# Linear attention and two mixtures: q and k rotated in two halves of time, gate weights loaded earlier, clears moved to GpSimd, logits in two products

**Trace summary.** The page is one execution under the profiler, slowest core; times in us unless marked ns, Lnnn a source line. Parts: engine busy times, 40 slices in busy tenths (PEclk is TensorE's granted clock), DMA queues, the critical chain, the costliest instruction groups (busy, mean ns, idle before and its releaser), DMA issues.

```text
span 2838.1 us, 49980 instructions
## 1 busy us (share of the span) xinstructions
PE 2438.2 (86%) x22049; PEld 2156.3 (76%) x22049; DVE 1605.0 (57%) x2435; ACT 916.1 (32%) x1485; POOL 248.9 (9%) x196
## 2 busy tenths in 40 slices
PE   1365546555769999999999999999999999999999
PEld 1354545444758888869999999999999999999998
DVE  7888898888659888853334333333333333333333
ACT  2244324432359888831111111111111111111111
POOL 0000000000026666600000000000000000000000
PEclk8565656666679999999999999999999999999999
DMA  1002210221150000010000000000000000000001
GB/s 48 32 36 60 61 27 36 82 61 38 28 189 17 1 1 1 1 45 23 23 2 21 23 23 1 23 23 2 22 23 23 1 23 23 2 22 23 0 12 56
DMA packets 62280, 82.03 MB, mean 29 GB/s; under 512 B 27504, under 2 KB 44144, under 8 KB 62064
## 3 DMA queue, kind: packets, MB, share of 16 engines
q1 hardware_dynamic: 62064, 78.83, 8.6%
HBM read 64.67 MB, written 14.16 MB: 28 GB/s over the span
## 4 chain that ended last, share of the span: by engine, by line
PE 71%; ACT 1%; DVE 1%; issue 1%; DMA 1%; POOL 0%; SPq 0%; ACTq 0%; DVEq 0%
PE bank L806 23%; PE bank L808 23%; PE bank L807 23%; PE bank L356 0%; PE bank L369 0%; PE bank L392 0%; DMA Wg<-in_moe_w_gate 0%; POOL gl L942 0%; DVE KQ L423 0%; PE bank L407 0%; PE bank L382 0%; DMA entry<-in_moe_w_out 0%; PE bank L308 0%; PE bank L409 0%; ACT x_rest L890 0%
## 5 line engine op out<-in xcount | busy, mean ns | idle before, releaser
L1172 ACT ACTIVATE Hh<-bank 128x512 fp32r<-128x512 f32 x384 | 229.5, 598 | 1310.2 <-PE bank L808 1310.2
L1120 DVE SCALAR_TENSOR_TENSOR Hl<-bank,Hh 128x512 fp32r<-128x512 f32 x384 | 265.4, 691 | 522.3 <-ACT Hh L1172 521.9
L806 PE MATMUL bank<-W2h,Hh 128*128 128x384 f32 x1536 | 514.3, 335 | 0.0
L808 PE MATMUL bank<-W2h,Hl 128*128 128x384 f32 x1536 | 514.1, 335 | 0.0
L807 PE MATMUL bank<-W2l,Hh 128*128 128x384 f32 x1536 | 513.6, 334 | 0.0
L1136 DVE SCALAR_TENSOR_TENSOR acc<-bank,Pw,acc 128x384 f32<-128x384 f32 x336 | 207.7, 618 | 412.9 <-PE bank L808 412.0
L808 PE MATMUL bank<-x_rest,W1l 128*128 128x512 f32 x960 | 374.8, 390 | 0.0
L807 PE MATMUL bank<-x_rest,W1h 128*128 128x512 f32 x960 | 374.6, 390 | 0.0
L806 PE MATMUL bank<-x_rest,W1h 128*128 128x512 f32 x960 | 373.9, 389 | 0.0
L806 PEld LDWEIGHTS bank<-W2h,Hh 128*128 128x128 f32 x1536 | 288.4, 188 | 3.1
L807 PEld LDWEIGHTS bank<-W2l,Hh 128*128 128x128 f32 x1536 | 288.4, 188 | 3.1
(11 more groups left out here) (165 smaller groups left out, 3638.7 us busy)
## 6 DMA issues: line engine op xcount, KB each, us to landing
entry<-in_moe_w SPq DMA_DIRECT2D x32, 768.0 KB, 6.0
x_rest<-x_store SPq DMA_DIRECT2D x10, 768.0 KB, 8.4
entry<-in_a_re SPq DMA_DIRECT2D x8, 576.0 KB, 3.9
entry<-in_a_im SPq DMA_DIRECT2D x8, 576.0 KB, 4.9
entry<-in_q SPq DMA_DIRECT2D x8, 576.0 KB, 5.9
K<-in_k SPq DMA_DIRECT2D x8, 576.0 KB, 6.8
Vs<-in_v SPq DMA_DIRECT2D x8, 576.0 KB, 6.2
x_store<-yh SPq DMA_DIRECT2D x16, 288.0 KB, 3.4
```

Of the source, the lines that this page charges most:

```text
L806: pe.matmul(out, ah, bh, start=first, stop=False)
L808: return pe.matmul(out, al, bh, start=False, stop=last)
L1120: ve.scalar_tensor_tensor(out=Hl[hb][:, f, :], in0=bank[f][:, :], scalar=0.0, in1=Hh[hb][:, f, :].bitcast(F32), op0=ALU.max, op1=ALU.subtr ...
L1172: ac.activation(Hh[hb][:, f, :], bank[f][:, :], ACT.Relu).then_inc(A.sem, A.tick("hidden_high", u, n, f))
```

**Timings so far.**

| what | us |
|---|---|
| median of 3 runs | 2836.62 (2835.92 to 2837.68) |
| the profiled execution's own time | 2839.42 |
| its span | 2838.1 |
| busy in the span: TensorE, VectorE, ScalarE, GpSimd | 2438.2, 1605.0, 916.1, 248.9 |
| attention (to the first feed-forward matmul) | 0 to 791 |
| of 270 to 360, about one unit of 90: VectorE, TensorE, ScalarE busy | 79.04, 52.31, 33.18 |
| TensorE busy of 1330 to 2838 (experts) | 1503.87 |
| first load of a_im: issued, issue to landing | 3.07, 6.9 |

**Task.**

```python
def attn(q, k, v, a_re, a_im):                 # 4 x 8 heads, 768 steps, 48 channels
    mag = np.sqrt(a_re * a_re + a_im * a_im)
    scale = np.minimum(mag, 0.999) / (mag + 1e-06)
    a_re_n, a_im_n = a_re * scale, a_im * scale
    for t in range(S):                          # complex state, one 48 x 48 matrix a head
        new_re = ar * S_re - ai * S_im          # ar, ai: a_re_n, a_im_n at t
        new_im = ar * S_im + ai * S_re
        S_re, S_im = new_re + kv, new_im        # kv: outer product of k and v at t
        y[:, :, t] = np.einsum('bhd,bhde->bhe', q[:, :, t], S_re)

def moe(x, w_in, w_out, a, b):                  # x: 3072 tokens x 384, 2048 hidden
    h = x @ w_in
    P = a[0] + a[1] * h + a[2] * h**2 + a[3] * h**3
    Q = 1.0 + np.abs(b[0]) * np.abs(h) + np.abs(b[1]) * h**2
    return (P / (Q + 1e-06)) @ w_out

def moe2(x, w_gate, w1, w2):                    # 8 experts, 1024 hidden
    logits = x @ w_gate                         # 3072 x 8
    P = np.exp(logits - logits.max())           # then 8 rounds of row and column scaling
    for e in range(8):
        out += P[:, e:e + 1] * (np.maximum(x @ w1[e], 0.0) @ w2[e])
```

**Patch.**

- q and k are rotated in two halves of 12 steps: VectorE makes the running product, q and k of the first half, then of the second. TensorE transposes and ScalarE copies 3 groups at a time in the same order. One multiply writes both parts of the complex product. `WEAVE_NATURAL` has other steps, and the idle steps inside `natural` are fewer.
- At the start GpSimd clears the block buffers and `AT`; VectorE clears 2 PSUM banks instead of 8, and ScalarE no longer waits for the clears before its first squares.
- The gate weights are loaded during attention. In the feed-forward stage the tiles of x are loaded after the weight pieces, with one semaphore a tile.
- The high and low part of the gate weights lie side by side as 16 columns, so that a logit tile takes two products a step (by x high and by x low) where it took three; the parts are added in the turn of the logits, by a matmul with `fold`. This adds the product of the low parts.
- The first expert's weights are loaded when VectorE is done with the feed-forward stage rather than all engines; ScalarE splits them after the first logit tile instead of the fourth.

```diff
-WEAVE_NATURAL = (2, 1, 1, 2, 2, 3, 3, 4, 4, 4, 3, 2, 1)
+WEAVE_NATURAL = (2, 1, 1, 2, 2, 4, 5, 6, 2, 3, 2, 1)
...
-    L_x, L_tile = count("x_stored", 16), count("x_tile_loaded", 16)
+    L_x = count("x_stored", 16)
+    L_tile = [count(f"x_tile{n}_loaded", 16) for n in range(NTT)]
...
-    Wg, Wg_h, Wg_l = (sb(ctx, n, [P, KD, E], t) for n, t in (("Wg", F32), ("Wg_h", F32R), ("Wg_l", F32R)))
+    Wg = sb(ctx, "Wg", [P, KD, E])
+    Wg_hl = sb(ctx, "Wg_hl", [P, KD, 2, E], F32R)
+    fold = sb(ctx, "fold", [2 * E, E])
     neg_a = [small[:, i:i + 1] for i in range(4)]
...
+    ve.tensor_tensor(fold[:, :], ident[0:2 * E, 0:E], ident[0:2 * E, E:2 * E], ALU.add).then_inc(V.sem, V.tick())
     ve.memset(ones[:, :], 1.0).then_inc(V.sem, V.tick())
...
-    ve.tensor_scalar(small[:, 0:4], small[:, 0:4], -1.0, None, ALU.mult).then_inc(V.sem, V.tick())
+    ve.tensor_scalar(small[:, 0:4], small[:, 0:4], -1.0, None, ALU.mult).then_inc(V.sem, V.tick("constants"))
...
-        GROUPS = [(name, i) for name in ("decay", "q", "k") for i in range(6)]
+        GROUPS = [("decay", i) for i in range(6)] + [(name, 3 * part + i) for part in range(2) for name in ("q", "k") for i in range(3)]
...
-                for _ in range(6):
-                    yield
-                for name in ("q", "k"):
-                    pe.wait_ge(V.sem, V.at(name + "_turned", u))
-                    for i in range(6):
-                        turn(u, name, i)
-                        if i % 3 == 2:
-                            yield
+                for _ in range(3):
+                    yield
+                for part in range(2):
+                    for name in ("q", "k"):
+                        pe.wait_ge(V.sem, V.at(name + "_turned", u, part))
+                        for i in range(3):
+                            turn(u, name, 3 * part + i)
+                        yield
+                    if part == 0:
+                        yield
+                        yield
 
             def unit(u):
...
-                tt(g4(w0), g4(re), over_group(0), ALU.mult)
-                tt(g4(w2), g4(im), over_group(1), ALU.mult)
-                yield
-                tt(g4(w1), g4(im), over_group(0), ALU.mult)
-                tt(g4(w3), g4(re), over_group(1), ALU.mult)
-                settle()
-                yield
-                tt(re, w0, w2, ALU.subtract)
-                tt(im, w1, w3, ALU.add)
-                ve.memset(PG[:, 0, 0, :], 1.0).then_inc(V.sem, V.tick())
-                ve.memset(PG[:, 1, 0, :], 0.0).then_inc(V.sem, V.tick())
-                settle()
-                yield
-                ve.wait_ge(L_qk.sem, L_qk.at("q and k", u))
-                tt(QP[:, :, 0, :], nat(Q), nat(re), ALU.mult)
-                tt(QP[:, :, 1, :], nat(Q), nat(im), ALU.mult, "q_turned", u)
-                yield
-                tt(KP[:, :, 0, :], nat(K[:, :]), nat(re), ALU.mult)
-                tt(KP[:, :, 1, :], nat(K[:, :]), nat(im), ALU.mult, "k_turned", u)
-                yield
+                for part in range(2):
+                    gs, cols = slice(part * NGRP // 2, (part + 1) * NGRP // 2), slice(part * NAT // 2, (part + 1) * NAT // 2)
+                    ts = slice(part * SEG // 2, (part + 1) * SEG // 2)
+                    tt(g4(w0)[:, gs], g4(re)[:, gs], over_group(0)[:, gs], ALU.mult)
+                    tt(g4(w2)[:, gs], g4(im)[:, gs], over_group(1)[:, gs], ALU.mult)
+                    tt(g4(w1)[:, gs], g4(im)[:, gs], over_group(0)[:, gs], ALU.mult)
+                    tt(g4(w3)[:, gs], g4(re)[:, gs], over_group(1)[:, gs], ALU.mult)
+                    settle()
+                    yield
+                    tt(re[:, cols], w0[:, cols], w2[:, cols], ALU.subtract)
+                    tt(im[:, cols], w1[:, cols], w3[:, cols], ALU.add)
+                    if part:
+                        ve.memset(PG[:, 0, 0, :], 1.0).then_inc(V.sem, V.tick())
+                        ve.memset(PG[:, 1, 0, :], 0.0).then_inc(V.sem, V.tick())
+                    settle()
+                    ve.wait_ge(L_qk.sem, L_qk.at("q and k", u))
+                    rotation = C[:, :, cols].rearrange("p c (t d) -> p t c d", d=HD)
+                    tt(QP[:, ts], nat(Q)[:, ts].unsqueeze(2).broadcast_to([P, SEG // 2, 2, HD]), rotation, ALU.mult, "q_turned", u, part)
+                    yield
+                    tt(KP[:, ts], nat(K[:, :])[:, ts].unsqueeze(2).broadcast_to([P, SEG // 2, 2, HD]), rotation, ALU.mult, "k_turned", u, part)
+                    yield
 
...
 
-            for b in blk:
-                ve.memset(b[:, :, :], 0.0).then_inc(V.sem, V.tick())
-            ve.memset(AT[:, :, :], 0.0).then_inc(V.sem, V.tick())
-            for bk in bank:
+            for bk in bank[5:7]:
...
+            ve.wait_ge(G.sem, G.at("blocks_cleared"))
...
+                if u == 0:
+                    ac.wait_ge(V.sem, V.at("constants"))
...
-                for _ in range(4 + 1 + len(DIST) + 6):
-                    yield
-                for name in ("q", "k"):
-                    for i in range(6):
-                        take_turned(u, name, i)
-                        if i % 3 == 2:
-                            yield
+                for _ in range(4 + 1 + len(DIST) + 4):
+                    yield
+                for part in range(2):
+                    for name in ("q", "k"):
+                        for i in range(3):
+                            take_turned(u, name, 3 * part + i)
+                        yield
+                    if part == 0:
+                        yield
 
...
+            ac.wait_ge(G.sem, G.at("blocks_cleared"))
...
+        def gpsimd_attention():
+            for b in blk:
+                po.memset(b[:, :, :], 0.0).then_inc(G.sem, G.tick())
+            po.memset(AT[:, :, :], 0.0).then_inc(G.sem, G.tick("blocks_cleared"))
 
...
+                    sp.dma_start(Wg[:, :, :], io["moe2_w_gate"].rearrange("(k p) e -> p k e", p=P)).then_inc(L_wg.sem, L_wg.tick("w_gate"))
                 if u + 1 < NU:
...
+                    sp.wait_ge(V.sem, V.at("k_turned", u + 1, 1))
                 if u + 2 < NU:
...
-        ac.wait_ge(V.sem, V.at("cleared"))
         pe.wait_ge(V.sem, V.at("cleared"))
-        po.wait_ge(V.sem, V.at("cleared"))
         tensor_attention()
         vector_attention()
         scalar_attention()
+        gpsimd_attention()
         sync_attention()
...
-                        pe.wait_ge(L_tile.sem, L_tile.at("x tile", tile))
+                        pe.wait_ge(L_tile[tile].sem, L_tile[tile].at("x tile", tile))
...
+            ve.tensor_tensor(Wg_hl[:, :, 1, :], Wg[:, :, :], Wg_hl[:, :, 0, :].bitcast(F32), ALU.subtract).then_inc(V.sem, V.tick("gate_low"))
...
+            ac.copy(Wg_hl[:, :, 0, :], Wg[:, :, :]).then_inc(A.sem, A.tick("gate_high"))
...
                 sp.wait_ge(c.sem, c.at("attention"))
-            for n in range(1, 4):
-                load_x(n)
             for j in range(2 * N_PIECE - 2):
                 sp.wait_ge(V.sem, V.at("split", j))
                 load_piece(j + 2)
-                if j in (2, 4):
-                    load_x(3 + j // 2)
-                if j == 1:
-                    sp.dma_start(Wg[:, :, :], io["moe2_w_gate"].rearrange("(k p) e -> p k e", p=P)).then_inc(L_wg.sem, L_wg.tick("w_gate"))
+            for n in range(1, NTT):
+                load_x(n)
...
+        lgT = acc[0:2 * E, 0:n_lg, :].rearrange("e n d -> e (n d)")
...
+                    for i in range(2):
+                        ins = pe.matmul(bank[n][0:2 * E, :], Wg_hl[:, k, :, :].rearrange("p c e -> p (c e)"), x_tile(n)[:, i, k, :],
+                                        start=k + i == 0, stop=k + i == KD)
                 ins.then_inc(T.sem, T.tick("logits", n))
             pe.wait_ge(A.sem, A.at("logits", NTT - 1))
             for n in range(NT):
-                ins = pe.matmul(bank[7][:, n * E:(n + 1) * E], lgT[:, n * P:(n + 1) * P], ident[0:E, 0:E],
-                                is_transpose=True, start=True, stop=True)
+                ins = pe.matmul(bank[7][:, n * E:(n + 1) * E], lgT[:, n * P:(n + 1) * P], fold[:, :], start=True, stop=True)
             ins.then_inc(T.sem, T.tick("logits_turned"))
...
-                ac.copy(lgT[:, n * TT:(n + 1) * TT], bank[n][0:E, :]).then_inc(A.sem, A.tick("logits", n))
-                if n == NTT // 2:
+                if n == 1:
                     split(0)
+                ac.copy(lgT[:, n * TT:(n + 1) * TT], bank[n][0:2 * E, :]).then_inc(A.sem, A.tick("logits", n))
...
                     sp.wait_ge(A.sem, A.at("expert_split", u - 1))
                     sp.wait_ge(V.sem, V.at("expert_split", u - 1))
+                else:
+                    sp.wait_ge(V.sem, V.at("g", NF - 1))
                 e, half = divmod(u, 2)
...
                 sp.dma_start(out_v[:, n * PT:(n + 1) * PT, :], acc[:, n * PT:(n + 1) * PT, :]).then_inc(L_out.sem, L_out.tick("out"))
             sp.wait_ge(L_out.sem, L_out.at("out"))
 
-        for c in (T, V, A, G):
```

(18 more changed lines are left out.)

**Estimate beforehand.** VectorE was taken to bound attention units (79 of 90 us busy), TensorE the experts, which stay unchanged. Gains at start, units, entry and logits, 7.5 + 3.5 + 15 + 12 + 4 = 42 us, give 2795 us, between 2778 and 2813.

**After the run.** Change in run time: -1.8%.

The changed kernel takes 2784.99 us (median of 4, 2783.04 to 2786.75) against 2836.56 us (median of 4): ratio 0.9821, 95% interval 0.9809 to 0.9834. That is 51.6 us faster.

What follows compares the result with a forecast made beforehand.

Steps and rivals of the forecast that it cites:

- Start: Kernel start: ScalarE, freed of waiting for VectorE's clears, begins its first squares at about 10 us instead of 17.5; 7.5 us less.
- halves in the first preparation: First preparation: most of the first six ScalarE copies run beside the second half's rotation; about 3.5 us less.
- Steady units: Overlapped attention units: halves transposed earlier cut VectorE's 4.9 us wait for large blocks by 2.5; seven units, 15 us; least certain.
- Entry to feed-forward: Seam after attention: TensorE idles 16.7 us because ScalarE waits for gate weights landing after x; loading changes save 12 us.
- Logits: Logit tiles before the experts: six matmuls a tile instead of nine; six tiles give 4 us if the first expert's split is ready.
- The slower outcome: Attention units: in-order queues wait for one another, 5 us more in each of seven; about 2845 us, chance of slower 0.02.

**Why the forecast of 42 us came near the 51.6 us measured, with one wrong reason in its largest term.**

**Main cause.** The largest part of the gain, 29 us, lies in the overlapped attention units, and it comes from the new steps of the weave, not from the halves. With q and k rotated whole again but the new steps kept, the kernel took 2785.3 us against 2785.0 for the change; with the old steps as well, 2814.3. In the old weave VectorE made an operand for TensorE's small transpose and wanted the result as its next work, inside one step, while TensorE was still in earlier work: 2.45 us of idle VectorE in six of seven units, 0.85 in the other, and 0.6 in each at a second such place, 19.8 us in all. With two step ends moved to fall between making and use, and all else of the old steps kept, the kernel took 2792.9 us, 21.4 less than 2814.3. The rest, about 8 us, goes with the other new steps, in which the running product and q are made one step earlier: VectorE's wait for TensorE's large blocks was 35.3 us with the old steps and 22.2 with the new, rotation whole in both. That these blocks then stand less behind the transposes of q and k is likely, but no run shows it by itself.

**Start: 7.5 us expected from ScalarE no longer waiting for the clears, and 3.5 from halves in the first preparation.** Right in size: 7.7 and 2.9. The first squares start at 9.83 us, when a_im has landed. ScalarE's freedom alone would not have given that: in the kernel before, VectorE's own clears ran to 17.5 us, and its first work on the squares could not have begun before their end.

```profile
12.36 4.27 DVE L598 MEMSET bank<- 128x512 f32 x8
...
17.29 0.17 DVE L602 MEMSET EX<- 48x128 f32 x1
...
19.92 1.36 DVE L426 SCALAR_TENSOR_TENSOR W<-W 128x1152 f32<-128x1152 f32 x1 [2.46 <-ACT W L613]
```

By estimate from these rows freeing ScalarE alone is worth some 2.5 us (19.92 to 17.46); the rest needs the clears that went to GpSimd or were dropped. No run separates the two. Putting the rotation back to whole, on the old steps and on the new, started the first unit at 67.8 and 68.1 us instead of 64.9. This is the one place where halves still show, in the profile: here nothing overlaps the preparation.

**Steady units: 2.5 us a unit, 15 in all, from halves that shorten VectorE's wait for the large blocks.** The step of the prediction that failed, in size and in reason. The forecast looked at the largest wait of VectorE in one unit (4.9 us) and tied it to the halves; it passed over the wait of 2.5 us for the segments, which the same view of that unit showed, and did not ask what the new steps do.

```profile
DVE X L429 <- PE bank L325: 2.5, 1, 2.5
```

The new steps took that wait away whole and the halves were not needed: 29 us instead of 15. Halves alone, on the old steps, gained 19.6 us (2814.3 to 2794.7), with VectorE's wait for the large blocks down from 35.3 to 18.5 us, so the mechanism named exists; but it buys the same idle time as the pace, and after the pace it is worth nothing in the overlapped units. That the sum came near is in part luck: the units gave 14 us more than forecast, the logits nearly 5 less.

**Entry to the feed-forward stage: 12 us, because ScalarE sat behind the gate weights, which land after x.** The size was near (14.5), the reason half wrong. From the first feed-forward matmul to the third block it took 22.7 us before and 8.1 after; with the gate weights loaded early but x again ahead of the weight pieces it took 20.9 us, and the kernel 2799.8 us. The order of the loads is what counts: ScalarE's 21 us behind the gate weights only covered the wait for the weight piece itself, which was queued behind the same tiles of x and in the kernel before landed at about 810.3 us (issued at 798.32, 12.0 to landing), hardly earlier than the gate weights at about 811.5 (802.12 and 9.4). The gate weights put back alone, with the pieces ahead of x, were not run. The Trainium skill, DMA: Bandwidth & Descriptors, section "Two DMAs through the same engine are not ordered", says that descriptors within one queue of one DMA engine start in order, though they are pipelined; the trace agrees, with 11.2 us from the issue of the piece behind x (763.51) to ScalarE's use of it (774.68), against 4.9 us without x ahead (752.36 to 757.26).

**Logits: 4 us from two products instead of three.** The products did give 4.1 us (14.2 to 10.1), but the forecast left out the turn, which the diff changes from a transpose to a matmul: 48 instructions in 7.01 us instead of 24 in 1.64. The stage lost 0.6 us. With transposes put back (and the product with the low part of the gate weights left out) the time from the first logit to the first up product was 10.7 us instead of 17.7. About 1.6 of the 7.01 us are the lower granted clock in that stretch (0.77, against 1.00 for the transposes): in six executions with this matmul, its time multiplied by the granted clock is 5.3 to 5.4 us. The Trainium skill, Perfetto Trace Analysis, section "Transposes", advises a transpose over a standard matmul wherever the operation is logically one; this case agrees, by 5.4 us as measured and by an estimate of 3.7 us at one clock.

**Beyond the sum.** The feed-forward steps after the entry took 2.8 us less, which was not forecast; their cause was not looked for. The slower outcome that the forecast allowed for, in-order queues that wait for one another under the new pace at 5 us a unit, did not come: over the overlapped units VectorE's new waits amount to about 11 us against 47 us that went.

**What to carry to other kernels.**

Where several in-order engines are woven by steps, look for places where one engine makes an operand, another turns it, and the first needs the result back at once: put a unit of independent work between making and use, by moving where the step ends, before splitting the work into smaller pieces. Two remedies for the same idle time do not add, so test each with the other present and absent. The wait that an engine is charged with names only what came last: after the gate weights had been taken away, the weight piece, behind the same tiles of x, ended nearly the same wait.

**What was not expected of the hardware.**

A memset of 128 x 3072 f32 took 2.66 us on GpSimd, and 2.62 us on VectorE before: the clears took no longer there, ran beside VectorE's other work, and the profile shows no engine waiting for them. A matmul of f32 operands with 16 rows and 8 columns shows as two weight loads and two products, 24 calls as 48, at 146 ns each on average; the transposes of 8 rows show once, at 68 ns each. The granted clock was 0.77 in the stretch of the f32 turn and 1.00 in that of the transposes, so a part of that difference is the clock: scaled by the granted clock the 146 ns become about 112, an estimate that six executions at clocks from 0.66 to 0.80 bear out.
